# A fused attention and two-layer network on one core: the first column pair by eight plain products

### Which function is being tuned?

```python
# 4 batches, 8 heads, 576 tokens, head_dim 64; all float32
kv  = einsum('bhsd,bhse->bhde', k, v)
out = einsum('bhsd,bhde->bhse', q, kv)
out = out / sqrt(mean(out * out, axis=-1) + 1e-6) * g_norm
x = out.transpose(0, 2, 1, 3).reshape(2304, 512)
h = x @ w_in                       # 512 x 2048
x = (h * sigmoid(h)) @ w_out       # 2048 x 512
return ((x @ w_a) * (x @ w_b)) @ w_out2   # 512 x 1536, 1536 x 512
```

### What does the change do?

For group 0 the first pair of the first layer is computed by the eight plain products of quarters; the four quarters of the weight tile are split once each. The sums of x (n = 1, 2, 4, 5) are first used by the second pair, whose products go in the order 5, 3, 0, 1, 2, 4, 6 and whose weights are made by `second_up`. The plain quarter of x with n = 7 lies where the sum n = 4 will lie; the sums are stored in the place of x_lo. Half of the first weight tile is issued on each of the two queues, behind the third pair of heads. The kv products of the next pair of heads are put between those of q and kv. The order of DVE, ACT and POOL through the first two pairs is changed to suit.

```diff
@@ -60,13 +60,21 @@
     SLOTS = 12
     SLOT_BANKS = (2, 1, 1, 1, 1, 1, 1, 0, 0, 1, 1, 1)
-    FIRST_STEPS = (0, 5, 3, 1, 2, 4, 6)
-    FIRST_ROUNDS = ((0, 0), (5, 0), (0, 1), (5, 1), (3, 0), (6, 0), (3, 1), (1, 0), (1, 1), (2, 0), (2, 1),
-                    (4, 0), (4, 1), (6, 1))
-    POOL_RESTS = (((0, 0), (5, 0), (0, 1), (5, 1)), (3, 6))
-    DVE_RESTS = (((3, 0), (3, 1), (1, 0), (1, 1), (2, 0), (2, 1), (4, 0), (4, 1), (6, 0), (6, 1)),
+    PLAIN = ((0, 0, BANK_A, True), (0, 1, BANK_C, True), (7, 0, BANK_B, True), (3, 2, BANK_A, False),
+             (6, 2, BANK_B, False), (3, 3, BANK_C, False), (7, 1, BANK_A, True), (6, 3, BANK_A, False))
+    PLAIN_SLOT = (0, 2, 1, 3)
+    FIRST_TILES = (0, 3, 1, 2)
+    FIRST_ENDS = {0: 3, 3: 4, 1: 5, 2: 7}
+    FIRST_BANK = {0: BANK_A, 1: BANK_C, 2: BANK_A, 3: BANK_B}
+    SECOND_STEPS = (5, 3, 0, 1, 2, 4, 6)
+    FIRST_ROUNDS = ((0, 0), (7, 0), (0, 1), (7, 1), (3, 0), (6, 0), (3, 1), (6, 1), (5,), (1,), (2,), (4,))
+    POOL_RESTS = (((0, 0), (7, 0), (0, 1), (7, 1), (5, 0), (5, 1)), (3, 6))
+    DVE_RESTS = (((3, 0), (6, 0), (3, 1), (6, 1), (2, 0), (2, 1), (1, 0), (1, 1), (4, 0), (4, 1)),
                  (0, 1, 2, 4, 5))
...
+        def raw_half(c):
+            src = w_in.rearrange("(c p) n -> p c n", p=P)[:, 2 * c:2 * c + 2, 0:2 * P]
+            return raw[:, 0, :].rearrange("p (c n) -> p c n", c=KT)[:, 2 * c:2 * c + 2], src
...
@@ -361,8 +407,8 @@
                     for half in range(2):
                         sp.dma_start(gcol[half * HALF:(half + 1) * HALF, 0:1],
                                      g_norm.rearrange("(p a) -> p a", a=1)).then_inc(g_in, 16)
-                if h == 1:
-                    load_raw(0)
+                if h == 2:
+                    sp.dma_start(*raw_half(0)).then_inc(raw_in[0], 16)
             load_heads(0)
             load_raw(1)
...
+            def second_up():
+                b11, b12, b21, b22 = quarters(1)
+                nc.gpsimd.tensor_tensor(t2, b22, b12, ALU.subtract).then_inc(w_sum, 1)
+                pool.wait_ge(w_sum, 1)
+                ready(1, 5, t2)
...
+                ready(1, 2, t0)
+                ready(1, 4, b22)
+                pool.wait_ge(w_ready, weight(1, 2) + 1)
+                nc.gpsimd.tensor_tensor(t0, b21, t1, ALU.subtract).then_inc(w_sum, 1)
+                pool.wait_ge(w_sum, 4)
+                ready(1, 6, t0)
+            def head_pairs():
+                def turned(G, h):
+                    for j in range(JS):
+                        by_tiles(G, h, j)
+                turned(0, 0)
+                turned(0, 1)
+                turned(0, 2)
+                b11, b12, b21, b22 = quarters(0)
+                split(0, PLAIN_SLOT[0], b11)
+                half_rest(0, 0)
+                half_rest(7, 0)
+                turned(0, 3)
+                split(1, PLAIN_SLOT[1], b12)
+                split(2, PLAIN_SLOT[2], b21)
+                half_rest(0, 1)
+                half_rest(7, 1)
+                split(3, PLAIN_SLOT[3], b22)
+                half_sum(5, 0)
+                half_sum(5, 1)
                 half_sum(1, 0)
                 half_sum(2, 0)
-                half_sum(4, 0)
+                turned(1, 0)
+                half_rest(5, 0)
+                half_rest(5, 1)
...
+            def plain(k):
+                n, w, bank, begins = PLAIN[k]
+                pe.wait_ge(w_ready, w + 1)
+                at = PLAIN_SLOT[w]
+                for c in range(2):
+                    pe.wait_ge(*x_split(0, n, c))
+                    hi, lo = w_hi[:, at, c, :], w_lo[:, at, c, :]
+                    for w_part, x, first, last in ((hi, x_hi, c == 0, False), (hi, x_lo, False, False),
+                                                   (lo, x_hi, False, c == 1)):
+                        for s in range(2):
+                            mm = pe.matmul(ps[:, bank + s, 0:PART], w_part,
+                                           x[:, x_place(n), c, s * PART:(s + 1) * PART],
+                                           start=(begins and first), stop=last, skip_group_check=not begins)
+                mm.then_inc(prod, 1)
             def may_begin(u, n):
...
@@ -732,26 +804,29 @@
                 pe.wait_ge(x_kept, UNITS)
                 pe.wait_ge(n_ready, UNITS)
-                step(0, 3)
-                step(0, 1)
+                plain(2)
+                plain(3)
                 attend(1)
-                step(0, 2)
+                plain(4)
                 attend(2)
+                plain(5)
                 attend(3)
-                step(0, 4)
+                pe.wait_ge(g_ready, g_count(0, 0))
+                plain(6)
                 attend(4)
-                step(0, 6)
+                plain(7)
                 attend(5)
                 attend(6)
             def layer1(pp):
                 u, t = prods_of(pp)[0], 0
-                for n in range(STEPS):
+                for at, n in enumerate(SECOND_STEPS if pp == 1 else range(STEPS)):
                     half(u, n, 0)
                     if pp < PAIR0[1]:
-                        attend(STEPS * pp + n)
+                        attend(STEPS * pp + at)
                     half(u, n, 1)
-                    for _ in range(TILES_AFTER[n]):
+                    for _ in range(TILES_AFTER[at]):
                         down1(pp - 1, t)
                         t += 1
...
@@ -797,25 +872,24 @@
             kv(0, 0)
             for j in range(JS):
                 q_turn(0, 0, j, j)
-            kv(0, 1)
-            for j in range(JS):
-                q_kv(0, 0, j, 3 + j)
-            for h in range(1, PAIRS):
+            for h in range(PAIRS):
                 for j in range(JS):
-                    q_turn(0, h, j, j)
+                    if h:
+                        o_turn(0, h - 1, j, j)
+                    q_kv(0, h, j, 3 + j)
+                    if j == 1 and h + 1 < PAIRS:
+                        kv(0, h + 1)
                 if h + 1 < PAIRS:
-                    kv(0, h + 1)
-                for j in range(JS):
-                    o_turn(0, h - 1, j, j)
-                    q_kv(0, h, j, 3 + j)
+                    for j in range(JS):
+                        q_turn(0, h + 1, j, j)
             pe.wait_ge(x_kept, UNITS - JS)
-            step(0, 0)
+            plain(0)
             for j, bank in enumerate((2, 6, 7)):
                 o_turn(0, 3, j, bank)
             pe.wait_ge(n_ready, UNITS)
-            step(0, 5)
+            plain(1)
...
@@ -975,31 +1056,48 @@
             def first_pair():
                 half_round(3, 1)
-                half_round(1, 0)
-                half_round(1, 1)
-                part(0, 0)
-                half_round(2, 0)
+                half_round(6, 1)
                 attend(0, True)
-                half_round(2, 1)
-                part(0, 1)
-                half_round(4, 0)
-                half_round(4, 1)
+                first_round(5)
+                first_round(1)
+                sigmoid(0, 0)
                 attend(1, True)
-                part(0, 2)
-                sigmoid(0, 0)
+                first_round(2)
+                g_round(0, 0)
+                sigmoid(0, 3)
                 attend(2, True)
-                half_round(6, 1)
+                g_round(0, 3)
+                sigmoid(0, 1)
                 attend(3, True)
-                g_round(0, 0)
-                sigmoid(0, 1)
+                g_round(0, 1)
                 attend(4, True)
-                g_round(0, 1)
                 sigmoid(0, 2)
                 attend(5, True)
                 g_round(0, 2)
                 attend(6, True)
-                sigmoid(0, 3)
-                g_round(0, 3)
+                first_round(4)
...
@@ -1062,32 +1160,34 @@
             for h in range(PAIRS):
                 for which in range(3):
                     nc.scalar.dma_start(*heads(0, h, which, 1)).then_inc(q_in[h] if which == 2 else kv_in[h], 16)
+                if h == 2:
+                    nc.scalar.dma_start(*raw_half(1)).then_inc(raw_in[0], 16)
             act.wait_ge(consts, 3)
             nc.scalar.activation(eps_col[:, 2:3], eps_col[:, 1:2], ACT.Sqrt)
             kv_keep(0, 0)
-            kv_keep(0, 1)
             for h in range(PAIRS):
                 for j in range(JS):
                     if h:
                         keep(0, h - 1, j, j)
                     square(0, h, j, 3 + j)
+                    if j == 1 and h + 1 < PAIRS:
+                        kv_keep(0, h + 1)
                 if h == 3:
                     half_round(3, 0)
                     half_round(6, 0)
                 root(0, h)
-                if h < 2:
-                    kv_keep(0, h + 2)
                 if h in (1, 2):
                     half_round(0, h - 1)
-                    half_round(5, h - 1)
+                    half_round(7, h - 1)
             act.wait_ge(rms, PAIRS)
             nc.scalar.activation(eps_col[:, 2:3], eps_col[:, 1:2], ACT.Sigmoid)
```

(99 more changed lines are left out.)

227 lines of the change are left out of this document (111 added, 116 removed).

### Where does the old version spend its time?

The page is one execution under the profiler, slowest core; times in us unless marked ns, Lnnn a source line. Parts: engine busy times, 40 slices in busy tenths (PEclk is TensorE's granted clock), DMA queues, the critical chain, the costliest instruction groups (busy, mean ns, idle before and its releaser), DMA issues.

```text
span 913.4 us, 16938 instructions
## 1 busy us (share of the span) xinstructions
PE 865.5 (95%) x6552; PEld 817.6 (90%) x6552; DVE 519.3 (57%) x819; ACT 286.2 (31%) x484; POOL 627.7 (69%) x878
## 2 busy tenths in 40 slices
PE   4687989999999999999999999999998999999998
PEld 4577989998998999999989999999997999999996
DVE  1486564557777656556684552553565645535536
ACT  2475454444453222223441221221242211211210
POOL 1597455554577777775578877977979777767760
PEclk9899999999999999999999999999999999999999
DMA  9814140500111111111101111110210151111103
GB/s 243 193 46 103 35 115 24 147 25 24 48 47 35 59 41 32 45 47 48 47 25 47 47 47 43 52 47 26 68 47 24 47 151 47 47 47 48 47 24 104
DMA packets 38766, 55.61 MB, mean 61 GB/s; under 512 B 2592, under 2 KB 23072, under 8 KB 38688
## 3 DMA queue, kind: packets, MB, share of 16 engines
q1 hardware_dynamic: 36240, 49.82, 19.7%
q10 hardware_dynamic: 2448, 4.72, 1.8%
HBM read 49.81 MB, written 4.72 MB: 60 GB/s over the span
## 4 chain that ended last, share of the span: by engine, by line
PE 83%; DVE 7%; POOL 2%; DMA 2%; ACT 2%; issue 2%; SPq 1%; ACTq 0%; POOLq 0%
PE ps L660 44%; PE ps L701 7%; PE ps L703 7%; PE ps L702 7%; PE ps L723 5%; PE ps L725 5%; PE ps L724 5%; DMA kvq<-in_v_dram 2%; PE ps L615 1%; DVE g_lo L1237 1%; DVE x_lo L1164 1%; PE ps L625 1%; DVE xy L1251 1%; PE ps L590 1%; DVE held L1211 1%
## 5 line engine op out<-in xcount | busy, mean ns | idle before, releaser
L660 PE MATMUL ps<-x_hi,w_hi 128*128 128x288 f32 x1120 | 243.3, 299 | 11.7 <-issue 4.0
L660 PE MATMUL ps<-x_lo,w_hi 128*128 128x288 f32 x1120 | 239.9, 296 | 0.0
L660 PE MATMUL ps<-x_hi,w_lo 128*128 128x288 f32 x1120 | 238.9, 295 | 0.0
L660 PEld LDWEIGHTS ps<-x_hi,w_hi 128*128 128x128 f32 x1120 | 183.3, 188 | 25.9 <-issue 10.9
L660 PEld LDWEIGHTS ps<-x_hi,w_lo 128*128 128x128 f32 x1120 | 180.6, 189 | 0.0
L660 PEld LDWEIGHTS ps<-x_lo,w_hi 128*128 128x128 f32 x1120 | 179.3, 188 | 0.0
L399 POOL TENSOR_SCALAR w_hi<-wt 128x256 fp32r<-128x256 f32 x160 | 72.6, 454 | 134.8 <-PE ps L660 130.7
L701 PE MATMUL ps<-g_hi,d_hi 128*128 128x288 f32 x512 | 154.2, 301 | 5.7 <-DVE xy L1251 5.5
L944 ACT COPY kept<-ps 128x576 f32<-128x576 f32 x120 | 77.2, 643 | 242.0 <-PE ps L660 241.4
L703 PE MATMUL ps<-g_hi,d_lo 128*128 128x288 f32 x512 | 150.9, 295 | 0.0
L702 PE MATMUL ps<-g_lo,d_hi 128*128 128x288 f32 x512 | 150.9, 295 | 0.0
(11 more groups left out here) (94 smaller groups left out, 1166.9 us busy)
## 6 DMA issues: line engine op xcount, KB each, us to landing
raw<-in_moe_w_out_dram SPq DMA_DIRECT2D x28, 512.0 KB, 3.8
raw<-in_moe_w_in_dram SPq DMA_DIRECT2D x16, 512.0 KB, 3.6
raw<-in_moe_w_a_dram SPq DMA_DIRECT2D x12, 512.0 KB, 3.6
raw<-in_moe_w_b_dram SPq DMA_DIRECT2D x12, 512.0 KB, 3.6
kvq<-in_k_dram SPq DMA_DIRECT2D x12, 288.0 KB, 5.4
kvq<-in_v_dram SPq DMA_DIRECT2D x12, 288.0 KB, 6.9
kvq<-in_q_dram SPq DMA_DIRECT2D x12, 288.0 KB, 8.7
out_dram<-xy SPq DMA_DIRECT2D x27, 128.0 KB, 2.4
```

The lines of the kernel that those rows point to most:

```text
L660: mm = pe.matmul(ps[:, bank + s, 0:PART], w, x[:, n, c, s * PART:(s + 1) * PART], start=(begins and first), stop=last, skip_group_check=no ...
```

### How long did it take before?

| | before |
|---|---|
| median of 3 runs | 916.89 us |
| profiled execution, its own time | 915.54 us |
| its span in the trace | 913.4 us |
| PE busy | 865.5 us (95%) |
| DVE busy | 519.3 us (57%) |
| ACT busy | 286.2 us (31%) |
| POOL busy | 627.7 us (69%) |
| share of PE in the chain that ended last | 83% |

### What happened to the run time?

Faster: a run takes 1.2% less time than it did.

The changed kernel takes 906.08 us (median of 4, 905.86 to 906.41) against 916.91 us (median of 4, 915.72 to 917.66) beside it: 10.8 us less, ratio 0.9883 with a 95% interval of 0.9866 to 0.99. The span went from 913.4 to 903.9 us. PE's busy time is nearly the same (865.5 and 864.6 us), so what went is idle time of PE. It went in two places: in the first 100 us PE is idle for 22.1 us instead of 28.4 us, and from 680 to 700 us for 0.95 us instead of 3.70 us.

The account below looks back on a forecast made before the run. From 50 to 80 us DVE and POOL, not PE, set the pace; PE bounds what follows. An earlier second pair and a vanished 1.58 us wait, less 2 us for late flushes, net about 7 us: 909.5 us, range 905.0 to 914.0.

Parts of the forecast that it names:

- net of about 7 us: Head stage and first two pairs: the path gets about 7 us shorter, and the gain stays.
- 6.3 to 7.3 us: Start of the second pair: begins at 67 to 68 us instead of 74.26 us.
- 1.6 us less 2 us: Behind the second pair's start: the 1.58 us wait at 79.25 us goes, late emptying of down banks costs about 2 us.
- all behind them bound by PE: Behind the first two pairs: PE sets the pace, so the gain of about 7 us stays.
- counted at 1.5 us: Head stage: moving the weight tile behind the third heads saves 2.2 us at 240 GB/s, of which 1.5 us counts.
- counted at about 5.5 us: First two pairs: their part of the net of about 7 us, beside the head stage's 1.5 us.
- second pair at 67 to 68 us: End of the first pair: the second pair begins then instead of at 74.26 us.
- released by POOL's weights: Start of the second pair: waits for POOL's second_up, which stands behind the last rests and the lower weights.
- 1.6 us for the eighth product: First pair: the added eighth plain product costs about 1.6 us of PE.
- late copies of the down tiles: Second pair: DVE, with rests to do until about 73 us, empties the down banks late, costing about 2 us.
- the 1.58 us that went: PE's wait for a kept part at 79.25 us in the kernel before: predicted to go.
- strongest way to the other side: Second pair: late POOL weights and DVE flushes make every step wait, about 918.5 us; slower by over 0.2%: chance 0.03.

Follow-up runs that it names:

- the improved one: Changed kernel with four rests of x moved later on DVE and flushes 10 and 11 put ahead of the first silu: 902.39 us.

### Why was the prediction right, and where its sum was not?

The prediction of 909.5 us with a range of 905.0 to 914.0 us held 906.08 us, and the direction was right. The agreement is in good part luck. The prediction looked only at the head stage and the first two pairs, where it had a net of about 7 us (its own terms, 6.3 to 7.3 us and 1.6 us less 2 us, add up to 5.8 to 6.8 us), and called all behind them bound by PE. At 680 us the changed kernel was in fact 7.1 us ahead, but 6.8 us of that came from the head stage (the attention of the first group, ahead of the first product), counted at 1.5 us, and 0.3 us from the two pairs, counted at about 5.5 us. Another 2.6 us came at 690 us, in the part that was taken as bound by PE.

**The main cause of the gain is the first weight tile's place in the DMA queues, and it was mis-sized.** It brought 4.4 of the 9.5 us by which the span became shorter. The prediction took the tile's 512 KB at the full 240 GB/s, 2.2 us, and counted 1.5 us of it. The first product in fact began 6.8 us earlier, at 42.63 instead of 49.42 us. With the whole tile alone put back into SyncE's queue behind the second heads, the changed kernel took 911.2 us instead of 906.1 us, and the first product came 4.4 us later; with the tile moved in the kernel before, together with one step of POOL's order, it came 4.4 us earlier and the time was 911.1 us. Two profiles of the changed kernel differ by 1.0 us at the first product, so 4.4 us is good to about that. The heads come in two halves over two queues, and both halves are needed. A tile in one queue delays that queue's half while the other queue runs ahead: in the kernel before ACT's queue had moved its last packet at 26.4 us, when the third kv product still waited for SyncE's queue until 28.8 us. The two queues did not share by bytes: from 16 to 24 us SyncE's queue moved 646 packets and ACT's 651, but 0.76 MB against 1.34 MB, since the tile's packets have 1 KB and those of the heads 2 KB. So the 4.3 us that 512 KB take at half of 240 GB/s are an estimate that came near, and not the mechanism. Split over both queues but left behind the second heads, the tile cost only 0.5 us at the first product, and 1.5 us of time (907.6 us). The page "DMA: Bandwidth & Descriptors" of the Trainium skill, section "Queues, rings and completion order", says that each DMA engine takes turns, by packets, between the queue rows that have work; the equal packet counts of the trace agree.

**The clock was not in the sum.** The kernel before waited 6.20 us for the third heads; the granted clock then was 0.50 (1.2 GHz), and the third kv product took 2.20 us. In the changed kernel it took 1.28 us at 1.00 (2.4 GHz). With the tile put back, the same instructions from the third kv product to the fourth took 9.49 us instead of 7.64 us. What of this reaches the end was not separated: with 36 transposes in that wait the clock fell later instead, and the time was 918.7 us. The page "TensorE: Matmul & The Clock Gate" of the Trainium skill, section "HAM oscillation — how this bites in real kernels", describes PE throttled after waits for DMA; the trace agrees.

**The rest of the head stage, 2.4 us,** is argued rather than shown. With the tile moved and seven products the first product began at 45.0 to 45.2 us instead of 42.63 us. There POOL's sum of x stands between rests (what the rounding of an operand leaves) and ACT waits for it, which the plain quarters avoid, and those runs also had a fall of the clock at 40 us. The runs do not part the two.

**The first two pairs gave almost nothing, where about 5.5 us were counted.** The prediction had the second pair at 67 to 68 us; it came at 62.88 us, 20.25 us behind the first product instead of 24.84 us. That distance is near the 19 to 20 us that the prediction implies, and 4.6 us were gained by it. The start was to be released by POOL's weights. They were ready at 61.8 us, and PE, busy without a gap from 50 to 60 us, came to them at 62.88 us without a wait. But 4.3 of the 4.6 us were lost again by 680 us. The kernel before with only the head stage changed, its first pair still by seven products, needed 636.6 to 636.8 us from the first product to there, the changed kernel 637.5 us in one profile and 638.9 us in another. So the eight plain products brought nothing behind the first product; what they may have brought is the 2.4 us ahead of it. The prediction also charged 1.6 us for the eighth product. With ten of its twelve matmuls left out the time was 906.5 us beside 905.9 us, and PE waited 0.97 us for DVE's rest of the first tile: the eighth product fills time in which PE would have waited, and is free.

**The late copies of the down tiles were right, and one more wait was missed.** The prediction put them at 2 us; PE waited 2.51 us at 70.93 us. It did not see the 1.88 us at 88.45 us, where copies stood behind a silu that waited for ACT. These two waits, 4.4 us together, stand against the 1.58 us that went. With four rests moved behind the first two copies the kernel took 904.2 us, and with two copies ahead of that silu as well 902.4 us beside 905.9 us.

**The 2.6 us at 690 us were not in the prediction.** Where the second layer of the second group begins, the kernel before let POOL make a rest of x ahead of the fifth weights, and PE waited 3.04 us for these weights. The change puts that rest behind the seventh weights (`x_rest` in `up` in place of `meanwhile`), and PE waits 0.45 us. This is read from the traces: no run made this edit alone, but every trace with the old order has the 3.0 us, and none with the new order has more than 0.5 us. The edit needs no plain product.

**What the place of the kv products does was not in the prediction.** It changes nothing in the head stage (42.55 and 42.63 us at the first product), and brings nothing in the kernel with seven products (912.9 us with the move, 911.1 us without). With the plain products it is worth about 2.7 us (908.8 us without it). At least 1.2 us of that are the start of the second pair: ACT rounds x earlier, POOL ends its weights 2.7 us sooner, and its sums no longer fall on DVE's rests (four of these took 5.79 us without the move, two of them 1.43 us with it). The remainder was not separated from a fall of the clock.

The strongest way to the other side, that every step of the second pair waits, did not come: from 72 to 84 us PE was busy for 11.47 of 12 us.

### What carries over to other kernels?

Where one operand arrives in halves over two queues, anything else in one of them holds back that queue's half, and small packets cost as many turns as large ones; put it on both, evenly, or behind what is waited for. An extra product is free where PE would wait for the helpers' sums, so price it by the wait and not by its own time. When a stage is shortened, look at the order of work on the helper engines behind it: here two moves of DVE's copies gave another 3.5 us. And compare the two traces from end to end before the gain is credited to the idea: 2.6 us of it came at 690 us, from a line of POOL's order that the change moved in passing.

### What did the runs show of the hardware that was not expected?

PE stops in the head stage without waiting for anything that the profile names, in the middle of a group of matmuls. Timeline of PE, changed kernel:

```profile
37.66 0.87 PE L666 MATMUL ps<-kv_sb,qT_sb 128*64 128x128 f32 x11
39.86 0.27 PE L666 MATMUL ps<-kv_sb,qT_sb 128*64 128x128 f32 x1 [1.33 <-issue]
```

It is 1.33 us here, 2.62 us with 36 transposes added to the kernel before, and 4.06 us with 24 added to the improved one; the kernel before has no such stop there. In the packets of the trace the instruction queue q8 lands 16 KB at 38.4, 41.8 and 39.6 us in these three, and PE goes on at 39.86, 43.34 and 41.20 us, about 1.5 us behind. The same holds for all thirteen such stops in the head stages of ten traces: PE goes on 1.4 to 1.8 us behind a landing of q8. That PE had run out of instructions is the reading that fits; no run tested it by itself. The page "Runtime: NRT & Kernel Launch" of the Trainium skill, section "Instruction fetch mechanics", calls this fetch mostly hidden; these traces show a stage of short matmuls where, on that reading, it is not. Transposes to hold the clock up can therefore cost more than they bring: 905.75 us with them, 902.39 us without.
